# Adding the causal mask of an attention on VectorE instead of TensorE, with a new order of the batch

**Profile.** The page is one execution under the profiler, slowest core; times in us unless marked ns, Lnnn a source line. Parts: engine busy times, 40 slices in busy tenths (PEclk is TensorE's granted clock), DMA queues, the critical chain, the costliest instruction groups (busy, mean ns, idle before and its releaser), DMA issues.

```text
span 592.8 us, 16242 instructions
## 1 busy us (share of the span) xinstructions
PE 569.0 (96%) x6842; PEld 475.9 (80%) x6842; DVE 339.7 (57%) x818; ACT 233.0 (39%) x517; POOL 227.6 (38%) x340
## 2 busy tenths in 40 slices
PE   0899899999999999999999999999999999999997
PEld 0356689999877789999967789999967789998675
DVE  7459778555476456565476456665576353223761
ACT  2634337111466344211466345212356342213652
POOL 6103413423368220533368211433268311212771
PEclk9999999999999999999999999999999999999999
DMA  8636523132110011122220012121000010000001
GB/s 287 191 106 181 139 82 84 43 84 68 35 65 2 34 35 49 49 74 69 46 68 2 23 44 51 47 57 39 2 1 1 24 45 1 0 1 2 1 1 67
DMA packets 39303, 32.63 MB, mean 55 GB/s; under 512 B 28800, under 2 KB 35584, under 8 KB 39104
## 3 DMA queue, kind: packets, MB, share of 16 engines
q1 hardware_dynamic: 36720, 24.71, 15.4%
q10 hardware_dynamic: 2512, 6.89, 3.3%
HBM read 27.07 MB, written 4.52 MB: 53 GB/s over the span
## 4 chain that ended last, share of the span: by engine, by line
PE 92%; DMA 3%; ACT 2%; DVE 1%; issue 1%; ACTq 0%; POOL 0%; SPq 0%; POOLq 0%
PE tb L941 39%; PE sA L941 29%; PE ob L941 9%; PE sB L941 8%; PE tb L1126 6%; DMA OT<-in_wout_t 2%; ACT RU L694 1%; DVE nmax L874 1%; PE tb L1040 1%; ACT pt L684 0%; PE sA L1040 0%; DMA AR<-in_i_gate 0%; ACTq L565 0%; ACTq L608 0%; POOL Y L519 0%
## 5 line engine op out<-in xcount | busy, mean ns | idle before, releaser
L941 PE MATMUL tb<-w_hi,VK 128*128 128x384 f32 x288 | 79.6, 342 | 0.0
L941 PEld LDWEIGHTS tb<-w_hi,VK 128*128 128x128 f32 x288 | 52.7, 188 | 1.0 <-issue 0.3
L508 POOL TENSOR_TENSOR KVN<-KVN,ecol 128x320 f32<-128x320 f32 x24 | 19.4, 808 | 84.0 <-DMA KVN<-in_kvN 77.6
L941 PE MATMUL tb<-w_lo,VK 128*128 128x384 f32 x144 | 48.5, 337 | 0.0
L874 DVE TENSOR_REDUCE nmax<-sA 128x1 f32<-128x640 f32 (+3 forms) x48 | 32.0, 708 | 18.5 <-PE sA L941 18.5
L534 POOL TENSOR_TENSOR rstd<-ve,mhalf 128x1 f32<-128x1 f32 x24 | 13.8, 574 | 74.4 <-DVE ve L839 74.3
L550 POOL TENSOR_SCALAR rr<-rs 128x2 f32<-128x2 f32 x48 | 10.7, 223 | 74.8 <-DVE wins L817 39.2
L552 POOL TENSOR_TENSOR rr<-rr,mone 128x2 f32<-128x2 f32 x48 | 34.1, 710 | 4.0
L830 DVE BATCH_NORM_STATS2 bst<-pt 128x6 f32<-128x512 f32 x24 | 16.6, 692 | 31.8 <-ACT pt L641 31.8
L860 DVE TENSOR_TENSOR tb<-tb,bias 128x384 f32<-128x384 f32 x24 | 13.6, 565 | 36.2 <-PE tb L941 35.1
L541 POOL TENSOR_TENSOR GS<-RU,GS 128x384 fp32r<-128x384 f32 x16 | 16.5, 1030 | 41.2 <-ACT GS L667 41.2
(11 more groups left out here) (231 smaller groups left out, 1630.7 us busy)
## 6 DMA issues: line engine op xcount, KB each, us to landing
qkT<-in_qkT SPq DMA_DIRECT2D x48, 160.0 KB
KVN<-in_kvN SPq DMA_DIRECT2D x24, 320.0 KB, 4.4
stage<-in_weights ACTq DMA_DIRECT2D x10, 384.0 KB, 4.2
out<-outb SPq DMA_DIRECT2D x24, 160.0 KB, 1.8
Y<-in_oN SPq DMA_DIRECT2D x3, 960.0 KB, 5.1
late<-in_wcat ACTq DMA_DIRECT2D x1, 1158.0 KB, 11.9
Y<-in_oN ACTq DMA_DIRECT2D x1, 960.0 KB, 9.8
OT<-in_wout_t ACTq DMA_DIRECT2D x1, 768.0 KB, 12.8
```

The source lines that it names most:

```text
L508: pool.tensor_tensor(kN[:, r, :, :], kN[:, r, :, :], wcol, ALU.mult).then_inc(kw_ready, 1)
L941: return nc.tensor.matmul(out, lhsT, rhs, start=start, stop=stop, **kw)
```

**Timings so far.**

| what | us |
|---|---|
| median of 3 runs | 592.7 (587.75 to 596.32) |
| the profiled execution: its time | 595.0 |
| its span in the profile | 592.8 |
| TensorE busy, of the span | 569.0 (96%), 6842 matmuls |
| VectorE busy | 339.7 (57%), 818 instructions |
| ScalarE busy | 233.0 (39%), 517 instructions |
| GpSimd busy | 227.6 (38%), 340 instructions |
| share of TensorE in the chain that ended last | 92% |
| TensorE's wait at the start, for the gates' preparation | 16.2 |
| mean granted TensorE clock | 0.997 |

**Computes.**

```python
def _attn_ref(q, k, v, i_gate, f_gate, o_gate):      # 4 batches, 8 heads, 768 steps, head_dim 40
    ...
    for t in range(S):
        ...
        C = f_stab * C + i_stab * outer(vt, kt)
        n = f_stab * n + i_stab * kt
        ...
        y[:, :, t] = o * h_tilde / denom

def _moe_ref(x, w_in, w_spatial, b_spatial, w_out):  # x 4 x 768 x 320, d_ff 1024
    h = np.maximum(x @ w_in, 0.0)
    u, v = (h[..., :d_ff // 2], h[..., d_ff // 2:])
    ...
    v_n = (v - mu) / np.sqrt(var + 1e-06)
    v_s = np.einsum('ts,bsd->btd', w_spatial, v_n) + b_spatial[None, :, None]
    return ((u * v_s) @ w_out)

def _moe2_ref(x, w_gate, wq, wk, wv, wo):            # 4 experts, head width 64
    ...
    for e in range(E):
        q = x @ wq[e]
        k = x @ wk[e]
        v = x @ wv[e]
        scores = scale * (q @ k.transpose(0, 2, 1))
        causal = np.triu(np.ones((S, S), dtype=bool), 1)
        scores = np.where(causal, -1000000000.0, scores)
        scores = scores - scores.max(-1, keepdims=True)
        a = np.exp(scores)
        a /= a.sum(-1, keepdims=True) + 1e-09
        ye = a @ v @ wo[e]
        ...                                          # the two best experts of a token are added up
```

**Modification.** The two mask products at the end of every `score` are gone. The last score product of a unit now signals `sc_full`. VectorE adds `causal` to the last 128 columns of the scores of both experts in PSUM, two instructions of 128x128 per unit, each of which signals `masked`, and waits for that before it takes the maxima. The `BATCH` list has the same words in another order; `RAMP` is unchanged.

```diff
@@ -82,16 +82,16 @@
 sp3.0 sp3.1 gated1 sp4.0 S2+ sp4.1 gated2 u6 gated3"""
 
 
-BATCH = """v3 v4 u1 kw0+ v5 u2 D0+ u3 vend u4 u5 S0+ sp0.0 sp0.1 O0+ kw1+ sig+ kw2+ D1+ sp1.0 S1+ sp1.1 sp2.0 D2+ O1+ sp2.1
-gated0 sp3.0 S2+ sp3.1 gated1 gated2 sp4.0 gated3 u6 sp4.1 sp5.0 gated4 D3+ O2+ sp5.1 u7 sp6.0 kw3+ gated5 S3+ sp6.1
-gated6 kw4+ sp7.0 sp7.1 D4+ O3+ vc0 q0.0 kw5+ S4+ q0.1 D5+ O4+ k0.0 xt0+ S5+ k0.1 gated7 vc1 O5+ vc2 vc3 xt1+ vc4 xt2+
-score0 vc5 score1 q1.0 gates q1.1 xt3+ k1.0 xt4+ xt5+ score2 score3 evict0.0 turn0.0 k1.1 evict1.0 score4 turn1.0
-evict2.0 turn2.0 pv0 evict2.1 keep0 score5 turn2.1 evict3.0 turn3.0 evict3.1 pv1 keep1 evict4.0 turn3.1 score6
-evict3.2 turn4.0 evict5.0 pv2 turn3.2 evict4.1 turn4.1 keep2 score7 turn5.0 evict5.1 evict6.0 score8 turn5.1 pv3
-evict6.1 keep3 turn6.0 turn5.2 evict5.2 score9 turn6.1 evict7.0 turn7.0 evict7.1 pv4 keep4 score10 evict8.0 evict7.2
-turn7.1 turn7.2 pv5 turn8.0 turn8.1 pv6 turn9.0 keep5 pv7 evict9.0 evict10.0 keep6 evict8.1 keep7 score11 evict9.1
-turn9.1 pv8 turn10.0 turn9.2 keep8 evict9.2 v0+ out2 out4 ship2 pv9 ship4 keep9 v1+ out3 ship3 pv10 keep10 evict11.0
-turn11.0 v2+ out5 pv11 out1 ship5 u0+ ship1 out0 ship0 keep11"""
+BATCH = """v3 kw0+ kw1+ u1 v4 v5 u2 u3 D0+ vend u4 u5 sig+ S0+ sp0.0 sp0.1 O0+ D1+ sp1.0 sp1.1 gated0 S1+ sp2.0 sp2.1 D2+ O1+
+sp3.0 kw2+ sp3.1 S2+ gated1 u6 sp4.0 u7 gated2 gated3 kw3+ O2+ D3+ sp4.1 sp5.0 sp5.1 sp6.0 S3+ sp6.1 xt0+ kw4+ O3+ D4+
+gated4 xt1+ sp7.0 sp7.1 kw5+ gated5 S4+ q0.0 gated6 k0.0 O4+ D5+ xt2+ k0.1 gated7 S5+ vc0 vc1 O5+ vc2 k1.0 vc3 xt3+
+score0 score1 vc4 vc5 q0.1 gates xt4+ q1.0 xt5+ score2 score3 k1.1 q1.1 evict0.0 evict1.0 turn0.0 score4 evict2.0 pv0
+keep0 turn1.0 turn2.0 evict2.1 score5 turn2.1 turn3.0 pv1 evict3.0 evict3.1 keep1 score6 turn3.1 turn4.0 evict4.0
+evict4.1 evict5.0 pv2 keep2 turn4.1 evict3.2 turn3.2 score7 evict5.1 evict6.0 score8 turn5.0 turn5.1 evict5.2 pv3
+turn6.0 evict6.1 keep3 turn5.2 score9 pv4 turn6.1 evict7.0 turn7.0 keep4 evict7.1 turn7.1 score10 pv5 turn7.2 turn8.0
+pv6 keep5 evict7.2 turn8.1 evict8.0 keep6 evict8.1 score11 pv7 keep7 evict9.0 turn9.0 turn9.1 pv8 evict9.1 evict9.2
+turn9.2 evict10.0 turn10.0 keep8 v0+ out2 ship2 out4 pv9 turn11.0 ship4 evict11.0 keep9 v1+ out3 ship3 pv10 keep10 v2+
+out5 ship5 pv11 keep11 out1 ship1 u0+ out0 ship0"""
 
 
 def step(word, b):
@@ -308,6 +308,7 @@
         t_in = sem("t_in")
         exp_table = sem("exp_table")
         lx_ready, lexp_ready, lchain = sem("lx_ready"), sem("lexp_ready"), sem("lchain")
+        masked = sem("masked")
         sc_full, max_ready, p_exp = sem("sc_full"), sem("max_ready"), sem("p_exp")
         rs_ready, rr_ready, p_scaled = sem("rs_ready"), sem("rr_ready"), sem("p_scaled")
         t_full, evicted, pv_full, o_kept = sem("t_full"), [sem("evicted_a"), sem("evicted_v")], sem("pv_full"), sem("o_kept")
@@ -869,8 +870,13 @@
                     if name == "score":
                         x = at[0]
                         dve.wait_ge(sc_full, NU * b + x + 1)
+                        w = (ORDER[x][1] + 1) * P
+                        for e in range(2):
+                            last = scores_of(x, e)[:, w - P:w]
+                            V.tensor_tensor(last, last, causal[:, :], ALU.add).then_inc(masked, 1)
                         for e in range(2):
                             n = 2 * x + e
+                            dve.wait_ge(masked, 2 * NU * b + n + 1)
                             V.tensor_reduce(nmax[:, n:n + 1], scores_of(x, e), AX.X, ALU.max, negate=True).then_inc(max_ready, 1)
                     if name == "evict" and EVN["turn", b, *at][0] == 1:
                         use = ("turn", b, *at)
@@ -1100,19 +1106,17 @@
                     take("score", b, x)
                 def part(e, c0, c1):
                     return mm(scores_of(x, e)[:, c0:c1], qS[HD * e:HD * e + HD, p, i * P:i * P + P],
-                              kS[HD * e:HD * e + HD, p, c0:c1], stop=(c1 < w))
+                              kS[HD * e:HD * e + HD, p, c0:c1])
 
                 if w <= 512:
                     part(0, 0, w)
-                    part(1, 0, w)
+                    y = part(1, 0, w)
                 else:
                     part(1, 0, w - 512).then_inc(side_done, 1)
                     part(0, 0, 512)
                     part(1, w - 512, w)
                     pe.wait_ge(side_done, SIDE[b, x])
-                    part(0, 512, w)
-                for e in range(2):
-                    y = mm(scores_of(x, e)[:, w - P:w], identb[:, :], causal[:, :], start=False, stop=True)
+                    y = part(0, 512, w)
                 y.then_inc(sc_full, 1)
 
             def turn(b, x, j):
```

**Outcome.** New time over old: 0.9909, so faster.

The changed kernel takes 586.2 us (median of 22 runs) against 591.4 us of the kernel before, run beside it (22 runs). The ratio is 0.9909 with a 95% interval of 0.9885 to 0.9934, which is 5.4 us of 591.4. They are not the quotients of the medians: a gain in us that stands beside a ratio is that ratio applied to the kernel before, and can differ from the difference of the medians by up to 1 us.

A forecast was written before the change was run, and what follows sets the result against it. The prediction took TensorE to bound the kernel, busy 96% of the span. It summed 592.7 - 6.3 for the mask products + 2 for stalls = 588.4 us and forecast 588.5 us, range 581.5 to 597.

The forecast's parts named there:

- TensorE bounds the kernel: Whole kernel, second attention too: TensorE busy 96% of the span, matmuls issuing nearly back to back despite recorded semaphore stalls.
- A pair of mask products: End of each unit's scores on TensorE: removal saves 0.12 us before transposes, 0.21 before scores; 5.8 us, up to about 7.
- The additions make each maximum 0.56 us later: VectorE, two 128x128 PSUM additions per unit at about 0.28 us: each maximum 0.56 us later, 27 us over the kernel.
- About 0.5 us per batch comes back as stalls: Loop of scores, maxima, exponentials, GpSimd and transposes: most delay absorbed, about 0.5 us per batch returns, 2 us in all.
- nearly full: VectorE in the dense 13 us stretch of an attention, four units: busy time goes from 10.3 to 12.5 us.
- The rest of the new order: Reordered words that TensorE runs back to back either way: given nothing, with an uncertainty of 2 us.
- The way to end slower: Dense stretches: VectorE becomes the limit, about half of 27 us lands on TensorE's chain, 601 us; over 2% slower, chance 0.08.

**Why the time came out as it did, and where the prediction held.**

A batch here is the distance between the first score products of the second and the third batch, read from one profiled execution of each kernel; "over four" is four times that, an estimate for the whole kernel.

**The main cause.** The 96 mask products left TensorE, which is the engine that sets the time. With no mask at all and everything else as before, the kernel took 585.4 us against 590.5 (ratio 0.9901), and a batch took 1.31 us less, 5.2 us over four. The changed kernel took 586.2 against 591.4 (ratio 0.9909), 1.45 us less per batch. The rest is two smaller terms of opposite sign: the new order is worth 0.58 us per batch without any mask, and the additions on VectorE cost 0.44 us per batch in it. The sum is -1.31 - 0.58 + 0.44 = -1.45 us per batch, about 5.8 us over four, against 5.4 timed.

This split depends on which step is taken first. With the order first, the sum is +0.63 for the new order with the products in place, -2.52 for leaving the products out of it, and +0.44 for the additions. The products are the largest term either way, but what they cost depends on what stands beside them: in the new order their slots are 2.06 us per batch instead of 1.50, and they also keep score products apart that touch without them, which takes 0.6 us more (11.50 us per batch against 10.87).

**The two halves need each other.** The mask on VectorE in the old order took 591.0 us (ratio 0.9991, 0.9953 to 1.003; by the period 0.65 us per batch gained, under half of 1.45). The new order with the mask still on TensorE was 3.8 us slower than before (ratio 1.0064, 1.0027 to 1.0101; 0.63 us more per batch). So the same new order costs 0.63 us per batch with the products and gives 0.80 with the additions. Of the 0.80, 0.58 is what it gives without any mask, and 0.22 is what it spares of the additions' cost, which is 0.66 us per batch in the old order and 0.44 in the new.

Point by point, the prediction said:

- *TensorE bounds the kernel, also in the second attention.* Right: with nothing put in their place, the products' 1.50 us per batch came off as 1.31.
- *A pair of mask products is worth the distance between starts, 0.12 us before a transpose and 0.21 before scores, 5.8 us up to about 7 in all.* Right in kind, a little high: the pairs' slots were 1.50 us per batch, and leaving them out gave 1.31 us per batch, 5.2 us in all.
- *The additions make each maximum 0.56 us later and add 27 us to VectorE.* Too much: they are 290 ns each but overlap, so the delay is 0.40 us and VectorE's busy time rose by 19.6 us.
- *About 0.5 us per batch comes back as stalls, 2 us in all.* Right: 0.44 us per batch, and the new order absorbs more than the old one, as it said. But VectorE was not nearly full: in the densest 13 us of the second attention it was busy for 10.6 us where 12.5 were expected, and in the 45 us around them for 31.0 where 35 were. The room that there is, is small all the same: with the additions made twice, the next 0.5 us ahead of each maximum costs 1.87 us per batch, four times the first dose. TensorE then waited most for copies out of PSUM that VectorE makes behind the additions (0.8 of 1.9 us of waits in a batch), and next for those of ScalarE (0.6).
- *The rest of the new order exchanges words that TensorE runs back to back either way, and is worth nothing.* This step failed. It is worth 0.58 us per batch with no mask, 0.80 with the additions, and -0.63 with the products, about 2.3, 3.2 and -2.5 us over four batches; the times alone confirm only the signs of the last two, as with no mask the medians are just 0.7 us apart. "Back to back" hid that the distance depends on the neighbours: two score groups that touch are 0.32 us apart for the first (282.36 to 282.68), and 0.42 plus 0.22 with a mask pair between them (284.05, 284.47, 284.69 in the kernel with the new order and the products). The new order brings such groups together, and behind seven of the twelve units' scores it puts further scores or products with the values, where the old order has one; with the mask between them it pays for the change of tile shape on both sides.

The total of 588.5 us, 4.2 below the 592.7 it started from, was near the 5.4 measured partly by luck: the missed gain of the order (2.3) is partly balanced by a price of the products that was set about 1 us too high. The time itself, 586.2, is 2.3 us below the 588.5 forecast, also because the 592.7 it started from was the median of three runs, and that of 22 was 591.4.

**The way to end slower** that the prediction named (half of VectorE's added work on the chain, 601 us) did not come about with one addition per expert and unit. With the additions made twice in the old order the kernel took 597.5 us against 591.5 of the kernel before, and 591.9 in the new order, so it was a matter of twice the work, and of the order.

What is argued and not shown: that the order's 0.58 us per batch without a mask comes from the neighbours on TensorE alone. The starts put 0.41 us of it at the score products, 0.24 at the output products and 0.44 at the products of the gated values, with 0.33 lost at the first products of the block and 0.18 at all the rest; no run moved a single word.

**What to carry to other kernels.**

Price an instruction on a full TensorE by the distance between starts that it takes from its neighbours, and look at the tile shapes on both sides of it: a small product of another tile shape between two of one shape costs more than its own slot. When work moves to another engine, try the move and the new order of the work separately: either alone can look useless or harmful, while both together pay. An engine that is 77% busy can still hold up others when work is put ahead of what they wait for, and doubling the added work shows how much slack the first dose used.

**What the runs showed of the hardware that was not expected.**

**At a change of tile shape TensorE loses about 0.1 us, on either side of it.** The tile shape is the pair with a star, the rows and columns of TensorE's array that a product takes. Four score products of 64x128 hold up a following score group by 0.32 us, and a following mask pair (128\*128) by 0.42. The mask pair holds up a transpose of its own shape by 0.12, a score group by 0.21 or 0.22. And the score group of 64x256 behind it holds up the next product of 128\*128 by 0.63 us, but by 0.53 behind a score group. So the pair that costs 0.12 ahead of a transpose costs 0.42 us between two score groups (1.27 us from the first group to what follows the second, against 0.85). That the tile shape is the cause is read from these neighbours; no run changed it alone. Timeline of TensorE after, then of the kernel with the new order and the products:

```profile
282.36 0.49 PE L947 MATMUL sB<-late 64*128 64x128 f32 x4
282.68 0.60 PE L947 MATMUL sA<-late 64*128 64x256 f32 x4
283.21 0.39 PE L947 MATMUL tb<-w_hi,GS 128*128 128x260 f32 x1
```

```profile
284.05 0.49 PE L941 MATMUL sB<-late 64*128 64x128 f32 x4
284.47 0.29 PE L941 MATMUL sB<-causal,identb 128*128 128x128 bf16 x2
284.69 0.70 PE L941 MATMUL sA<-late 64*128 64x256 f32 x4
285.32 0.29 PE L941 MATMUL sA<-causal,identb 128*128 128x128 bf16 x2
```

**TensorE starts at half speed for a time that differs between executions of the same code.** TensorE has waited for 16.2 us before its first instruction, and its first long run of products begins at about 19 us. In the kernel before, four products of 128x260 and, a little later, two of 128x512 take nearly twice as long as the same ones in the kernel with the mask on VectorE in the old order, where the code up to there is the same:

```profile
25.00 2.10 PE L941 MATMUL sA<-late,OT 128*128 128x260 f32 x4
28.77 2.07 PE L941 MATMUL tb<-late,OT 128*128 128x512 f32 x2
```

```profile
23.60 1.14 PE L947 MATMUL sA<-late,OT 128*128 128x260 f32 x4
25.67 1.12 PE L947 MATMUL tb<-late,OT 128*128 128x512 f32 x2
```

The first apply of the recurrence (its products with `Mst`) begins at 36.06 us in the one and at 30.34 in the other. The durations have nearly the ratio of the two levels of TensorE's clock, 1.2 and 2.4 GHz. The trace's own records agree: the first record of the granted clock, one of full speed, begins at 35.42 us in the kernel before and at 22.29 in the other. Ahead of it there is no record, and there the views print 1.00, which is no measurement. The Trainium skill, page "TensorE: Matmul & The Clock Gate", section "What's actually happening", says that the throttled state is the default and activity releases it; the trace agrees in that the full speed comes only some time after the idle 16.2 us. In the eight profiled executions, one of each kernel, that first record begins at 22.3 to 23.8 us in four and at 32.2 to 35.4 in the other four, and the code up to there is the same. The times of a kernel fall into two bunches, for the kernel before 587.5 to 591.6 and 593.7 to 596.8. The profiled executions with the late record belong to the upper bunches (595.0 here) and those with the early one to the lower; for the other runs it is inferred that the start makes the difference. It moves a single time by 4 to 6 us, as much as the effect studied here, so a comparison of a few single runs, or of two spans, would have given any sign: the profiled spans make the old order with the mask on VectorE 6.8 us faster than before (586.0 against 592.8), the ratio of the timed runs 0.5.

Near 70 us the granted clock falls once more to 0.5 for some us in seven of the eight profiled executions, between 0.6 us before and 2.1 us after the end of a wait of TensorE of 2.3 to 2.7 us. In the eighth, with no mask in the old order, that wait was 1.8 us and the granted clock stayed at 1.00.
